# Attention inside a fused kernel: later low halves, 1e-9 stored beside the sums, a hint on a loop, and scores of two batches together

## The edit

In the loop over batches, VectorE's low half of batch n-1 moves from the end of step n to step n+1, behind the first of the four masked scores there. The constant 1e-9 is stored once beside each sum, and a reduction over the pair takes the place of the addition of a constant tile. TensorE's loop takes two batches at a time: scores of n+2 and n+3 come first, then transposes, turn and outputs of one batch and those of the next; the loop carries a hint on its back edge. The number of batches, all matmuls and ScalarE's program stay.

```diff
-        s_min, s_sum, s_inv = (short_mem.place("s_" + n, [P, BUFS, 4], F32) for n in ["min", "sum", "inv"])
-        eps = short_mem.place("eps", [P, 4], F32)
+        s_min, s_inv = (short_mem.place("s_" + n, [P, BUFS, 4], F32) for n in ["min", "inv"])
+
+        s_sum = short_mem.place("s_sum", [P, BUFS, 4, 2], F32)
...
-                                   accum_out=s_sum[:, buf, u:u + 1]).then_inc(s_exp, 1)
+                                   accum_out=s_sum[:, buf, u, 0:1]).then_inc(s_exp, 1)
...
-            then(dve.memset(eps[:, :], 1e-9))
+            then(dve.memset(s_sum[:, :, :, 1:2], 1e-9))
...
-            def s_mask(n):
+            def s_mask(n, units=range(4)):
...
-                for u in range(4):
+                for u in units:
...
-                dve.tensor_tensor(s_inv[:, buf, :], s_sum[:, buf, :], eps[:, :], ALU.add).then_inc(s_added, 1)
+                dve.tensor_reduce(s_inv[:, buf, :], s_sum[:, buf, :, :], AX.X, ALU.add).then_inc(s_added, 1)
...
                     if n + 2 < BATCHES:
-                        s_mask(n + 2)
+                        s_mask(n + 2, range(1))
+                    if 2 <= n < BATCHES - 1:
+                        s_low(n - 2)
+                    if n + 2 < BATCHES:
+                        s_mask(n + 2, range(1, 4))
...
-                    if n >= 1:
+                    if n >= BATCHES - 2:
                         s_low(n - 1)
...
-                step(0)
-                step(1)
-                with pe.Fori(0, 3) as lap:
-                    for n in range(2, 2 + LAP):
-                        step(n, lap)
-                for n in range(2 + 3 * LAP, BATCHES):
-                    step(n)
+                def two_steps(n, lap=0):
+
+                    s_score(n + 2, lap)
+                    s_score(n + 3, lap)
+                    s_transpose(n + 1, lap)
+                    if n >= 1:
+                        s_turn(n - 1, lap)
+                    s_output(n, lap)
+                    s_transpose(n + 2, lap)
+                    s_turn(n, lap)
+                    s_output(n + 1, lap)
+
+                two_steps(0)
+                with nc.Fori(0, 3, engines=(pe.engine,), hint_back_edge=True) as lap:
+                    for n in range(2, 2 + LAP, 2):
+                        two_steps(n, lap)
+                two_steps(BATCHES - 4)
+                step(BATCHES - 2)
+                step(BATCHES - 1)
```

## What the kernel has to compute

```python
# q, k, v: 2 batches x 8 heads x 768 x 64, n_sink = 4, window = 128
scores = scale * np.matmul(q, k.transpose(0, 1, 3, 2))
keep = is_sink | in_window
scores = np.where(keep, scores, -1000000000.0)
scores = scores - np.max(scores, axis=-1, keepdims=True)
a = np.exp(scores)
a = a / (np.sum(a, axis=-1, keepdims=True) + 1e-09)
return np.matmul(a, v).astype(np.float32)
...
h = x @ w_in                      # 1536 x 512 @ 512 x 2048
r = np.maximum(h, 0.0)
return ((r * r) @ w_out)          # then the mixture of experts, 8 x (512 -> 1024 -> 512)
```

## Where the time went without the edit

| what | value |
|---|---|
| time, median of 3 runs (lowest to highest) | 710.6 us (710.16 to 712.47) |
| profiled execution: its own time, span in the profile | 711.62 us, 709.8 us |
| granted TensorE clock, whole span | 0.995 |
| busy, whole span: TensorE, VectorE, ScalarE | 696.9, 318.8, 280.0 us |
| busy, 11 to 88 us (attention, 77 us): TensorE, VectorE, ScalarE, GpSimd | 74.42, 66.50, 58.98, 29.47 us |
| chain of waits, 8 to 95 us, by line | exponentials L687 35.1%, masked scores L983 14.5%, copy of transposes L693 8.3% |
| VectorE, attention, mean of one: mask L983, norm L1024, low half L1030 | 369, 414, 422 ns |
| VectorE, idle before the low half L1030, waiting for ScalarE's high half | 8.3 us in 15 waits |
| TensorE, 8 to 95 us, longest idle that no engine released | 0.6 us, once |

### Profiler output for the unedited kernel

One profiled execution on the slowest core, in us unless ns is written; L12 is line 12 of the kernel. 1 busy time (PEld: TensorE's weight loads), 2 busy tenths in 40 slices (PEclk: granted clock), 3 DMA queues, 4 the chain that ended last, 5 costly groups with the idle time before them and its releaser, 6 DMA issues.

```text
span 709.8 us, 12450 instructions
## 1 busy us (share of the span) xinstructions
PE 696.9 (98%) x4976; PEld 623.0 (88%) x4976; DVE 318.8 (45%) x790; ACT 280.0 (39%) x563; POOL 119.5 (17%) x137
## 2 busy tenths in 40 slices
PE   8999999999999999999999999999999999999995
PEld 7888878888788887888889889999999999999984
DVE  6899845422313423124656164625344352625310
ACT  4777734322222223122632162535344444535310
POOL 4178000000000040000604211011110203021122
PEclk9999999999999999999999999999999999999999
DMA  8899309930000030004515809091735638181133
GB/s 252 255 326 294 116 8 367 388 110 1 0 1 1 0 122 1 0 1 150 194 46 217 245 9 316 5 306 24 270 66 191 145 93 232 47 286 25 24 40 47
DMA packets 40099, 92.63 MB, mean 130 GB/s; under 512 B 6762, under 2 KB 7018, under 8 KB 40042
## 3 DMA queue, kind: packets, MB, share of 16 engines
q1 hardware_dynamic: 33368, 78.21, 32.3%
q0 software_dynamic: 6528, 13.66, 9.5%
q10 hardware_dynamic: 146, 0.00, 0.0%
HBM read 67.03 MB, written 24.82 MB: 129 GB/s over the span
## 4 chain that ended last, share of the span: by engine, by line
PE 85%; ACT 7%; DVE 5%; issue 1%; POOL 1%; POOLq 0%; DVEq 0%
PE ps L1673 21%; PE ps L1480 18%; PE ps L1567 17%; PE ps L1706 15%; PE ps L1689 6%; ACT s_probs L687 4%; DVE s_probs L983 2%; PE ps L1659 2%; PE ps L1718 1%; ACT s_probsT L693 1%; PE ps L1575 1%; PE ps L1594 1%; PE ps L1588 1%; DVE s_inv L1016 1%; PE ps L1450 1%
## 5 line engine op out<-in xcount | busy, mean ns | idle before, releaser
L619 POOL DMA_INDIRECT out<-y_sb,meta_tok x32 | 52.2, 1631 | 262.7 <-ACT y_sb L856 143.0
L1208 DVE TENSOR_TENSOR w_lo<-w_raw,w_hi 128x2048 fp32r<-128x2048 f32 x36 | 82.5, 2291 | 27.1 <-ACT w_hi L794 27.0
L1269 DVE SCALAR_TENSOR_TENSOR hT_lo<-ps,hT_hi 128x416 fp32r<-128x416 f32 (+2 forms) x64 | 37.8, 592 | 118.2 <-ACT hT_hi L830 118.2
L993 DVE SCALAR_TENSOR_TENSOR g_sb<-ps,g_sb 128x512 f32<-128x512 f32 x48 | 33.2, 692 | 119.5 <-ACT g_sb L707 119.2
L707 ACT ACTIVATE g_sb<-ps 128x512 f32<-128x512 f32 x48 | 28.7, 597 | 142.1 <-PE ps L1480 140.7
L1567 PE MATMUL ps<-w_hi,gT_hi 128*128 128x512 f32 x184 | 72.5, 394 | 0.5 <-DVE gT_lo L1005 0.3
L1567 PE MATMUL ps<-w_lo,gT_hi 128*128 128x512 f32 x184 | 72.5, 394 | 0.0
L1567 PE MATMUL ps<-w_hi,gT_lo 128*128 128x512 f32 x184 | 71.5, 389 | 0.0
L1706 PE MATMUL ps<-hT_hi,w_hi 128*128 128x416 f32 x192 | 69.5, 362 | 0.0
L830 ACT ACTIVATE hT_hi<-ps 128x416 fp32r<-128x416 f32 (+2 forms) x64 | 33.1, 517 | 92.0 <-PE ps L1673 91.9
L794 ACT ACTIVATE w_hi<-w_raw 128x2048 fp32r<-128x2048 f32 x36 | 68.9, 1915 | 0.0
(11 more groups left out here) (188 smaller groups left out, 1223.7 us busy)
## 6 DMA issues: line engine op xcount, KB each, us to landing
w_raw<-w SPq DMA_DIRECT2D x32, 1024.0 KB, 9.3
v_sb<-v SPq DMA_DIRECT2D x8, 832.0 KB, 5.1
expert_rows<-pad_rows SPq DMA_DIRECT2D x24, 262.0 KB, 8.5
xg<-expert_rows SPq DMA_DIRECT2D x24, 212.9 KB
w_raw<-w_in SPq DMA_DIRECT2D x4, 1024.0 KB, 8.9
w_raw<-w_out SPq DMA_DIRECT2D x4, 1024.0 KB, 9.4
out<-pad_rows SPq DMA_DIRECT2D x16, 256.0 KB, 9.2
vt_sb<-v_tail SPq DMA_DIRECT2D x8, 480.0 KB, 7.0
```

The costliest lines, as they stand in the source:

```text
L619: pool.indirect_dma_start(out=out, out_offset=bass.IndirectOffsetOnAxis(ap=meta_tok[0:rows, s, t:t + 1], axis=0), in_=y_sb[0:rows, n % 2, ...
L993: dve.scalar_tensor_tensor(g_sb[:, b, :], ps[:, l1_bank(f, first), :], 0.0, g_sb[:, b, :], ALU.max, ALU.mult)\
L1208: dve.tensor_tensor(piece(w_lo, s, i), piece(w_raw, s, i), piece(w_hi, s, i).bitcast(F32), ALU.subtract).then_inc(ready, 1)
L1269: dve.scalar_tensor_tensor(hT_lo[:, fs[0]:fs[-1] + 1, cols], ps[:, H_BANKS[i % 3], 0:len(fs) * n].rearrange("p (f s) -> p f s", s=n), 0.0, ...
```

## Expected

Attention was bound by a 3.45 us chain per batch through ScalarE and VectorE, with TensorE close behind at 3.38. Terms +2.0 - 0.9 - 0.9 - 0.6 gave about -0.4 us; likeliest 709.6 us, range 706.8 to 712.2.

## On the chip

Slower: a run takes 1.8% more time than it did.

| | before | after |
|---|---|---|
| median (lowest to highest) | 711.42 us (710.16 to 712.47, 4 runs) | 723.04 us (721.37 to 727.03, 4 runs) |
| ratio, 95% interval | | 1.0178 [1.0147, 1.021] |
| profiled execution: own time, span | 711.62, 709.8 us | 724.66, 722.9 us |
| granted TensorE clock, whole span | 0.995 | 0.988 |
| transposes of the second batch start | 14.10 us | 14.97 us |

The kernel became slower by 1.8%. All of it is there when the MLP begins: 14.6 us later in the chains of waits of the two profiles. 1.5 us of that come back further on. The trace of the kernel before has a stretch of lower clock there, 0.83 on the mean of 370 to 380 us, which that of the kernel after has not: about 1.7 us, an estimate (0.17 of 10 us).

The account below looks back on a forecast made before the run.

Parts of the forecast that it names:

- The hint: On the back edge of TensorE's attention loop: worth at most the 0.6 us that TensorE waited once for nothing seen.
- Its own sum of -0.4 us: Whole kernel: +2.0 - 0.9 - 0.9 - 0.6, about -0.4 us, with some more if the new wait is smaller.
- The 150 ns of an undisturbed addition: Attention stage: adding 1e-9 costs 389 ns on average, where an undisturbed addition takes 150.
- The start: Start of attention: the fourth batch's scores fill an idle TensorE, -0.9 us.
- The later low half: Second turn of each pair waits 0.33 us for it; 7.1 us instead of 6.9, +2 us over ten pairs.
- The 1e-9 beside the sums: Attention stage: stretched additions lengthen four steps by 0.9 us in all, which a one-input reduction should lose.
- TensorE was hardly looser than the chain through ScalarE: Attention batch: TensorE's work 3.38 us against the chain's 3.45; freeing the chain gives at most about 0.07 us.
- The way to the other side: Attention pairs: late low half delays second turn, high half and exponentials 0.6 us a pair; near 713 us; slower: 0.15.

## Review

### Why the prediction was wrong

The forecast was 709.6 us, within 706.8 to 712.2; the kernel took 723.04, 1.8% more than before. It costed what changes inside a batch, and there its sizes held. The step that failed is that it put the taking together of two batches' scores at nothing but a gain, 0.9 us at the start: it never asked on which loads the scores depend that move forward. The hint, too, had no price but a gain. (Its own sum of -0.4 us gives 710.2; the 709.6 takes off 0.6 more for a wait smaller than estimated. The 150 ns of an undisturbed addition are not in the row that it names; the trace has 149 as the median.)

- **The main cause: scores asked for before q and k were there, a hinted loop that stops at its exit, and a slower clock behind each stop.** With TensorE one batch at a time, without the hint and with the rest of the change left in, the kernel took 711.63 us beside 711.6. With two batches together, but without the hint and with q and k issued ahead of v and the weights, it took 714.83; with the first two batches single besides, 713.58 beside 711.85, no longer to be told from the kernel before (ratio 1.0015, interval 0.9991 to 1.0039). In the changed kernel three pairs took 13.27, 10.34 and 11.47 us instead of 7.03; their stops add to 7.45 us, and the stretch behind them, at a mean granted clock of 0.74 to 0.85, cost 6.5 more: 14.0 of the 14.6 us by which the MLP starts later.
- **The two stops in the loop: not in the forecast.** Taking two batches' scores together moves every second one a batch forward against the outputs; the queue issues q and k only behind a wait for an output and a megabyte of weights. k landed at 37.2 us and was wanted at 34.4. With q and k issued ahead of v and the weights, and the hint left in, the second stop was gone and the first fell from 3.36 to 1.99 us, no longer a wait for a load; the kernel took 721.16 us.
- **The start, forecast as a gain of 0.9 us because the fourth batch's scores would fill an idle TensorE: a gain that hangs on a load.** They need k of the second pair of heads, and in TensorE's order they hold up the transposes behind them while they wait for it. In the profiled execution k took 9.3 us from its issue: the transposes began 0.9 us later, but the fifth batch's scores at 19.32 instead of 19.53 us, so that 0.2 us of the gain was left. In the run with both the hint gone and q and k issued first, k took 11.2 us: the stop was 2.66 us, and the fifth batch's scores began 3.3 us later than in the kernel before.
- **The hint, forecast at 0 to 0.6 us of gain: the wrong sign.** TensorE stopped for 2.51 us right behind the loop, in both kernels that were profiled with the hint, and in none of the others. Without it, nothing else changed, the pair behind the loop took 7.02 us instead of 11.47, the ratio to the kernel before fell from 1.0178 to 1.0108 (the two intervals just overlap), and the back edges showed no stop. With q and k issued first, taking the hint out brought 721.16 us to 714.83, clear of the noise.
- **The later low half, forecast to make the second turn of a pair wait 0.33 us, 7.1 us a pair: right.** The wait was 0.29 us, the pair 7.02; with the low half back in its step, in a kernel without the stops of the hint and the loads, a pair took 6.9.
- **The 1e-9 beside the sums, forecast at 0.9 us: the price of the instruction was right, the gain was not isolated.** The instruction went from 389 to 147 ns. From the fifth batch's scores to the MLP the kernel before took 69.4 us; ten calm pairs of 7.03 us would take 70.3. So the new wait outweighs this gain by 0.9 us, where the forecast had 2.0 - 0.9 = 1.1.
- **That TensorE was hardly looser than the chain through ScalarE: right.** A calm pair of 7.02 us less its wait of 0.29 leaves 3.37 us of TensorE's own work a batch; the forecast had 3.38. With that chain broken and TensorE one batch at a time the time stayed the same, there because a new loop through TensorE, 3.52 us a batch, took the place of the old one of 3.445.
- **The way to the other side, 713 us through a late low half: the wrong mechanism.** Putting the low half back made ten pairs 1.3 us shorter, a tenth of the 14.6 us lost.

What stays open: 0.2 to 2 us of stop in the loop's first lap, in the scores of the tenth batch, once the load is out of the way. It coincides in one run with a packet of the instruction queue; in three others that packet had ended, or nearly, when the stop began. Its size differs from kernel to kernel, and its cause stays open. Why the same load of k takes 9.3 us in one run and 11.2 in another is open as well.

### What to carry to other kernels

Before work is moved forward on one engine, list every wait of that piece, the loads with it, and follow each load back through its in-order queue: what it stands behind may wait for the very engine that was rearranged. A stop of a few microseconds on TensorE has to be priced about twice where the clock falls behind it: here 7.45 us of stops cost 14.0. And the engine that a list of waits names for a wait with several conditions should be checked against when that engine was done: three times in these traces it was a load.

### What the runs showed of the hardware

- With the hint on the back edge of a loop, leaving the loop stopped TensorE for 2.51 us in two kernels of different queue order, with one 0.02 MB packet of the instruction queue in that time; without the hint, neither leaving nor repeating the loop showed a stop, though such a packet moved at the same place.
- Behind seven stops of TensorE, of 1.58 to 3.36 us in four traces, the granted clock fell: 0.73 to 0.85 on the mean of the pair or the start that holds the stop or follows it, with transposes 0.21 instead of 0.11 us apart where they fell into the slow time. Behind stops of 1.47 and 1.52 us, in the run without the hint, and of 1.33 us, with the first two batches single, it stayed at 1.00.
- k of the second pair of heads, 456 KB, issued at 4.56 us behind the same loads, landed 9.2 us later in the kernel before, 9.3 in the kernel after, and 10.0 and 11.2 us later in two of the experiments.
- Two batches of scores back to back took 1.89 us, where one took 1.00 to 1.07: joining them saved TensorE 0.1 to 0.2 us a pair.
